# Loading the weights of an attention and two-FFN kernel in quarters during attention

### What is the reference?

```python
q_rot, k_rot = (rotate(q), rotate(k))
scores = scale * np.matmul(q_rot, k_rot.transpose(0, 1, 3, 2))
scores = scores - np.max(scores, axis=-1, keepdims=True)
attn = np.exp(scores)
attn = attn / (np.sum(attn, axis=-1, keepdims=True) + 1e-09)
x = np.matmul(attn, v)                  # then reshaped to (2304, 512)
...
h = x @ moe_w_in                        # 512 x 2048
x = (h - np.tanh(h)) @ moe_w_out        # 2048 x 512
...
h = x @ moe2_w_in
return (h * (1.0 / (1.0 + np.exp(-h)))) @ moe2_w_out
```

### What was edited?

The first four weights are loaded in quarters of 256 KB (`[:, q, :]` of the staging buffer). Weights 0, 1 and 2 take one quarter at the end of each of the pairs 0 to 11, and weight 3 takes its four quarters at the end of pair 13. Before, they were loaded whole at the end of the pairs 0, 1, 8 and 11. Every quarter increments the same semaphore by 16, and those who wait for a weight wait for the count at its quarter. The work that splits the weights keeps its places.

```diff
-        W_LOAD = {0: 0, 1: 1, 8: 2, 11: 3}
+        W_LOAD = {n: [(n // 4, n % 4)] for n in range(12)}
+        W_LOAD[13] = [(3, q) for q in range(4)]
+
+        def staged(w, q):
+
+            return 64 * (w // 2) + 16 * (q + 1) if w < 4 else 128 + 16 * (w // 2 - 1)
+
...
             def load_w(w):
+                sp.wait_ge(s_wl, w - 1)
+                sp.dma_start(stage[w % 2][:, :, :], w_src[w]).then_inc(s_ws[w % 2], 16)
+
+            def load_w_quarter(w, q):
                 if w >= 2:
                     sp.wait_ge(s_wl, w - 1)
-                sp.dma_start(stage[w % 2][:, :, :], w_src[w]).then_inc(s_ws[w % 2], 16)
+                sp.dma_start(stage[w % 2][:, q, :], w_src[w][:, q, :]).then_inc(s_ws[w % 2], 16)
...
-                if n in W_LOAD:
-                    load_w(W_LOAD[n])
+                for w, q in W_LOAD.get(n, ()):
+                    load_w_quarter(w, q)
...
             def weight_high_quarter(w, q):
                 g, kind = (w // 2) % NG, w % 2
-                sc.wait_ge(s_ws[w % 2], 16 * (w // 2 + 1))
+                sc.wait_ge(s_ws[w % 2], staged(w, q))
...
             def weight_high(w):
                 g, kind = (w // 2) % NG, w % 2
-                dve.wait_ge(s_ws[w % 2], 16 * (w // 2 + 1))
+                dve.wait_ge(s_ws[w % 2], staged(w, 3))
```

### What does the profiler show before the change?

One profiled execution on the slowest core, in us unless ns is written; L12 is line 12 of the kernel. 1 busy time (PEld: TensorE's weight loads), 2 busy tenths in 40 slices (PEclk: granted clock), 3 DMA queues, 4 the chain that ended last, 5 costly groups with the idle time before them and its releaser, 6 DMA issues.

```text
span 1096.6 us, 18105 instructions
## 1 busy us (share of the span) xinstructions
PE 1055.9 (96%) x7404; PEld 993.6 (91%) x7404; DVE 433.9 (40%) x696; ACT 412.0 (38%) x760; POOL 283.1 (26%) x127
## 2 busy tenths in 40 slices
PE   3889998989999999999999999999999999999998
PEld 2879997989999999999999999899889989899897
DVE  5567775765252323232232334523223232232322
ACT  2557776768523223232232322223223232222322
POOL 6687998873460000000000035600000000000000
PEclk9999999999999999999999999999999999999999
DMA  5445544542340000000000003200000000000000
GB/s 196 163 136 168 169 150 155 173 150 75 94 162 9 1 1 0 0 0 0 0 0 0 0 26 128 78 1 29 0 0 29 0 29 0 0 29 0 29 0 29
DMA packets 36368, 60.54 MB, mean 55 GB/s; under 512 B 15712, under 2 KB 18016, under 8 KB 34400
## 3 DMA queue, kind: packets, MB, share of 16 engines
q1 hardware_dynamic: 36320, 59.87, 16.8%
HBM read 50.46 MB, written 4.79 MB: 50 GB/s over the span
## 4 chain that ended last, share of the span: by engine, by line
PE 83%; DMA 6%; DVE 3%; SPq 2%; POOL 2%; ACT 2%; issue 1%; ACTq 0%; DVEq 0%
PE ps L722 34%; PE ps L741 18%; PE ps L736 17%; PE ps L592 4%; DMA vr<-vin 3%; PE ps L556 3%; PE ps L586 2%; PE ps L496 1%; PE ps L558 1%; DVE hm L919 1%; PE ps L622 1%; PE ps L546 1%; DVE wout_h L975 1%; DMA w_stage<-w_in 1%; DVE pl L930 1%
## 5 line engine op out<-in xcount | busy, mean ns | idle before, releaser
L722 PE MATMUL ps<-xs_h,win_l 128*128 128x384 f32 x768 | 258.6, 337 | 1.4 <-DVE xs_l L979 1.4
L722 PE MATMUL ps<-xs_h,win_h 128*128 128x384 f32 x768 | 257.6, 335 | 0.0
L722 PE MATMUL ps<-xs_l,win_h 128*128 128x384 f32 x768 | 257.2, 335 | 0.0
L884 ACT ACTIVATE g_h<-ps 128x384 fp32r<-128x384 f32 x192 | 94.4, 492 | 307.8 <-PE ps L741 135.1
L878 ACT ACTIVATE act<-ps 128x384 f32<-128x384 f32 x192 | 94.4, 492 | 247.3 <-PE ps L722 247.3
L722 PEld LDWEIGHTS ps<-xs_h,win_l 128*128 128x128 f32 x768 | 144.2, 188 | 7.5 <-issue 3.9
L722 PEld LDWEIGHTS ps<-xs_l,win_h 128*128 128x128 f32 x768 | 144.2, 188 | 3.5
L722 PEld LDWEIGHTS ps<-xs_h,win_h 128*128 128x128 f32 x768 | 144.1, 188 | 0.0
L919 DVE TENSOR_REDUCE hm<-ps 128x2 f32<-128x576 f32 x144 | 108.5, 756 | 61.5 <-PE ps L496 54.5
L736 PE MATMUL ps<-g_h,wout_l 128*128 128x384 f32 x384 | 128.3, 334 | 0.9 <-DVE g_l L1020 0.9
L736 PE MATMUL ps<-g_h,wout_h 128*128 128x384 f32 x384 | 128.3, 334 | 0.0
(11 more groups left out here) (86 smaller groups left out, 1600.3 us busy)
## 6 DMA issues: line engine op xcount, KB each, us to landing
raw<-qk SPq DMA_DIRECT2D x15, 1152.0 KB, 6.7
w_stage<-w_in SPq DMA_DIRECT2D x8, 1024.0 KB, 5.1
w_stage<-w_out SPq DMA_DIRECT2D x8, 1024.0 KB, 5.5
v<-vfull SPq DMA_DIRECT2D x16, 384.0 KB, 4.0
R<-inverse_sums SPq DMA_DIRECT2D x32, 144.0 KB, 3.1
out<-ostage SPq DMA_DIRECT2D x5, 768.0 KB, 3.5
vr<-vin SPq DMA_DIRECT2D x16, 192.0 KB, 6.5
ev<-ev SPq DMA_DIRECT2D x16, 144.0 KB, 2.3
```

The costliest lines, as they stand in the source:

```text
L722: last = mm(o, w[g][:, kk, c:c + 128], x[:, kk, :], start=(n == 0), stop=(n == 11))
L884: nc.scalar.activation(g_h[f % 2][:, :], ps[:, 4 + f % 4, 0:TN], ACT.Copy, scale=(1.0, 0.5)[L]).then_inc(s_gh, 1)
```

### What were the times without the change?

| what | before |
|---|---|
| median of 3 runs | 1104.18 us (1102.21 to 1105.56) |
| the profiled execution, its time | 1098.5 us |
| the profiled execution, its span | 1096.6 us |
| PE busy | 1055.9 us (96%) |
| VectorE busy | 433.9 us (40%) |
| ScalarE busy | 412.0 us (38%) |
| GpSimd busy | 283.1 us (26%) |
| raw q and k, 1152 KB, issue to landing, median | 6.7 us |
| `w_in` into its stage, 1024 KB, issue to landing, median | 5.1 us |
| `vr`, 192 KB, issue to landing, median | 6.5 us |

### Did it help?

Run time stayed within half a per cent, down by 0.41%.

The changed kernel takes 1098.08 us (median of 8 runs, 1093.64 to 1100.5) against 1102.18 us for the kernel before (8 runs). The ratio is 0.9959, 95% interval 0.9942 to 0.9977: it is 0.4% or 4.1 us faster. A second comparison on another occasion gave 0.9967 (0.9944 to 0.9991).

What follows compares the result with a forecast made beforehand. In attention, TensorE's work and the loop through the transfer queue were taken to bound each pair, with little slack. Quarters would cost 11.4 us and win at most 10.4 us: 1.0 us up, 1105.0 us, range 1099.5 to 1110.0 us.

Steps and rivals of the forecast that it cites:

- Each pair is a race between TensorE's work and a loop through the queue, with the landing of `vr` in the loop: Attention pairs: without a load the loop takes 14.98 us, TensorE is busy 14.62 to 15.10 us, so little slack.
- At most 10.4 us can be won, 9.1 us of waits and 1.3 us of clock: Attention: most the change could save, TensorE's four waits for `pl` plus low granted clock at the longest wait.
- The four whole loads stand behind TensorE's four waits: Attention: the whole weight loads were held to cause all four waits of TensorE for `pl`, 9.1 us together.
- The quarters cost 11.4 us, some 1.2 us in each of pairs 4 to 11: Quarter: 1.35 us of issue and landing; 9.6 us shows in pairs 4 to 11, 1.5 in first four, 0.3 pair 13.
- The burst in pair 13 costs 0.3 us: End of pair 13: four quarters of the fourth weight, with no raw load behind them, would cost 0.3 us.
- The sum, 1.0 us up at 1105.0 us: Whole kernel: 11.4 us given for 10.4 us won, so slower by 1.0 us, predicted at 1105.0 us.

### Why was the prediction wrong?

The main cause of the measured 4.1 us is that the whole megabyte of the fourth weight no longer stands in the queue just ahead of the raw q and k and of `vr`, V for the next pair. There `vr` landed only after 7.84 and 8.29 us in two profiles, TensorE stalled for 3.0 and 3.5 us, and in one of the two its granted clock then fell to half for 5 us of work. Three variants show it. With only that load moved from pair 11 to pair 13, all weights whole, the kernel took 1099.54 us, ratio 0.9960 (0.9943 to 0.9977), as much as the whole change. With that load left in its pair and issued just behind `vr`, it took 1099.33 us, ratio 0.9971 (0.9953 to 0.9989). With the quarters and no move it took 1103.46 us, ratio 0.9993 (0.9974 to 1.0012).

The gain comes in two parts. In two profiles of each kernel TensorE's waits for `pl` (the low part of the exponentials, from VectorE) were 9.5 and 14.1 us before and 9.8 and 8.2 us after, from 60 to 290 us. In the same part low clock cost 1.7 and 6.9 us before and nothing after. Over all runs the mean granted clock went from 0.992 or 0.993 up to 0.997. Taken over the span that is an estimated 4 to 5 us, an upper value, since it also counts low clock while TensorE is idle.

Point by point:

- **Each pair is a race between TensorE's work and a loop through the queue, with the landing of `vr` in the loop: right.** With the fourth weight issued in the same pair but just behind `vr`, the landing was 5.90 us, the stall 0.2 us rather than 3.0 to 3.5 us, and the kernel took 1099.33 us. The Trainium skill (DMA: Bandwidth & Descriptors, "Queues, rings and completion order") says that each DMA engine consumes the descriptors of one ring in order. This run agrees: `vr` landed in 5.90 us when it was issued ahead of the megabyte, and in 7.84 and 8.29 us when it was issued behind it.
- **At most 10.4 us can be won, 9.1 us of waits and 1.3 us of clock: wrong, and this is the step that failed.** The terms were read from one profiled execution of 1098.5 us and set against a median of 1104.18 us: the 5.7 us between the two, which the prediction had before it, were left out of what could be won. A second profile of the same kernel, with a span of 1105.8 us, had 14.1 us of waits and 7 us of clock, 21 us in all. The runs' clocks say the same: 0.997 in the first profile, 0.9924 on average in 35 runs. The clock was priced from a single low stretch, with none after the load of pair 11, where the second profile shows TensorE at half clock for 5 us after a stall of 3.5 us.
- **The four whole loads stand behind TensorE's four waits: a misreading.** Three waits (2.1, 3.6 and 3.0 us) follow the loads of pairs 1, 8 and 11. The fourth, 0.4 us, is in a pair with no load ahead of it, and the load of pair 0 leaves no such wait. The sum hardly changes by it.
- **The quarters cost 11.4 us, some 1.2 us in each of pairs 4 to 11: too large.** The changed kernel's waits for `pl` were 9.8 and 8.2 us in all, whatever their cause. Over the four pairs in which the changed kernel loads the second weight, from issue of `vr` to issue of `vr`, a pair took 15.0, 15.1, 15.4, 15.6 and 15.9 us in five profiles without a load there, and 15.3, 15.6 and 15.9 us in three with a quarter in each. That is 0.2 us more on average, less than the executions differ. A quarter took 0.59 us to issue, as forecast, but the issue of the raw q and k behind it fell from 0.58 to 0.43 us. Quarters aren't harmless: with quarters and no move, one `vr` behind a quarter took 9.29 us, and a stall of 3.1 us and low clock came behind it.
- **The burst in pair 13 costs 0.3 us: no cost is seen.** With a whole load there TensorE waited 0.4 us for `pl` from 205 us on, and the kernel before has the same 0.4 us at that place with no load near.
- **The sum, 1.0 us up at 1105.0 us: wrong in direction.** The costs given for the quarters (11.4 us) were somewhat high; the saving set against them (10.4 us) was far too low for a usual execution. Of the 6.9 us between 1105.0 and 1098.08 us another 2.0 us are the baseline: the median of the kernel before was 1104.18 us over 3 runs and 1102.18 us over 8.

The Trainium skill (TensorE: Matmul & The Clock Gate, Part 1) says that the array's clock falls to half when TensorE has been idle, and that the moment at which it changes differs between runs of the same kernel. The traces agree: stalls of 3.0 us and of 3.5 us behind the same load left 1.00 in one execution and 0.50 for 5 us in another.

What stays open: whether the quarters add anything to the move. The move alone had 0.9960 and the whole change 0.9959 and 0.9967. By the estimates the quarters without the move gave back about 2 us of clock and cost about 1 us elsewhere, and a net gain of that size is smaller than these runs can resolve. That quarters avoid long stalls is not shown either: the two profiles of the changed kernel have none over 2.3 us from 60 us on, but the one with quarters and no move has one of 3.1 us behind a quarter.

### What carries over to other kernels?

Put a bulk load behind the small transfer that the next step waits for, or where no such transfer follows; here the place alone was worth 0.4%, and smaller pieces alone nothing that could be told. Many short waits can cost less than few long ones of the same sum, because a long one often takes TensorE's clock as well. Before a saving is read from one trace, compare that execution's time and mean clock with those of the other runs: here it was 3.7 us short of the median and showed 11 us of waits and low clock, half of the 21 us of a longer one.

### What did the runs show of the hardware?

- The same program's waits, landings and clock vary from execution to execution. Two profiles of the kernel before had 9.5 and 14.1 us of waits for `pl` from 60 to 290 us, and median landings of `vr` of 6.5 and 7.4 us. 35 of its runs had mean clocks of 0.990 to 0.995 and took 1098.7 to 1109.9 us.
- `vr` (192 KB) landed 9.1 to 9.8 us after its issue in the four profiles in which the whole third weight (1 MB) was issued ahead of it and of the raw load, and after 7.2 to 7.9 us in the four in which a quarter of it (256 KB) was.
- From 60 us on, none of the stalls of TensorE of up to 2.3 us in the eight profiles (two of each kernel, four of its variants) came with a low stretch. Of the twelve of 2.35 to 3.8 us eleven did, but one of 3.0 us didn't. Before 60 us one of 2.3 us, after several others, did as well.
- The clock fell around the end of a stall, not at its start. In the kernel before, the slice of 1 us in which TensorE resumed after 3.6 us still had 1.00 and the next 0.61; in its second profile, with a stall of 3.45 us up to 244.75 us, it was 0.61 in the slice from 243 us. So most of a low stretch lay over busy time, and a stall cost up to about 2.5 us more than the profile's waits say.
